# Attention and two MLPs: TensorE takes two attention steps at a time

### What does this kernel compute?

```python
scores = scale * q @ k.T + bias            # B=2, H=8, S=768, D=64
scores = where(is_global | is_local, scores, -1e9)
a = exp(scores - max(scores)); a = a / (sum(a) + 1e-9)
x = (a @ v) as (1536, 512)
h = x @ w_in                               # 512 -> 1024
solu = h * softmax(h)
ln = (solu - mean(solu)) / sqrt(var(solu) + 1e-6) * g_ln
x = ln @ w_out                             # 1024 -> 512
h = x @ moe2_w_in                          # 512 -> 2048
out = (max(h, 0) + alpha * min(h, 0)) @ moe2_w_out
```

### What was edited?

TensorE's loop goes over pairs of steps: the scores of m and m+1, the transposes of m-2, the values of m-4 and m-3, the transposes of m-1. The transposed probabilities get a third buffer, so that the copies wait for the values of three steps back. VectorE's order follows the pairs (maxima of two steps, copies and inverses between them), ScalarE copies the global keys earlier, GpSimd's splits of the weights stand behind other steps, and the first up-projections come behind all scores. One block of filler transposes at the start goes, and the two PSUM banks of the first up-projection are exchanged.

```diff
-    WARM_STEP = (8, 16, 8)
+    WARM_STEP = (8, 16)
-        pT = at("pT", XH + 16384, [P, 2, 2, 2, 2, P])
+        pT = [at(f"pT{n}", off, [P, 2, 2, 2, P]) for n, off in enumerate((XH + 16384, XH + 20480, M2 + 28672))]
-            bank = banks[3 if m % 2 and m < STEPS - 1 else 0]
+            bank = banks[3 if m % 2 else 0]
-        hps = [banks[n][:, :, :].rearrange("p a n -> p (a n)") for n in (3, 0)]
+        hps = [banks[n][:, :, :].rearrange("p a n -> p (a n)") for n in (0, 3)]
# GpSimd
-            IN_AT = {5: 0, 7: 1, 9: 2, 11: 3, 13: 4, 14: 5, 16: 6, 17: 7}
-            X_AT = {19: 0, 20: 1}
+            IN_AT = {4: 0, 5: 1, 7: 2, 9: 3, 11: 4, 13: 5, 15: 6, 17: 7}
+            X_AT = {19: 0, 21: 1}
# TensorE
-            for m in range(STEPS):
+            for m in range(0, STEPS, 2):
                 scores(m)
+                scores(m + 1)
+                if m < 2 * len(WARM_STEP):
+                    keep_busy(WARM_STEP[m // 2])
+                if m >= LAG_T:
+                    transposes(m - LAG_T)
                 if m >= LAG_V:
                     values(m - LAG_V)
-                elif m > 0:
-                    keep_busy(WARM_STEP[m - 1])
+                    values(m + 1 - LAG_V)
                 if m >= LAG_T:
-                    transposes(m - LAG_T)
-                if m == STEPS - 2:
-                    pe.wait_ge(max_done, 4 * m)
-                    pe.wait_ge(wi_ready, 2 * KD)
-                    up(0, 0, parts=range(0, 2))
-                if m == STEPS - 1:
-                    up(0, 0, parts=range(2, 4))
+                    transposes(m + 1 - LAG_T)
+            pe.wait_ge(wi_ready, 2 * KD)
+            pe.wait_ge(max_done, 4 * (STEPS - 1))
+            up(0, 0, parts=range(0, 2))
+            transposes(STEPS - 2)
             values(STEPS - 4)
-            transposes(STEPS - 2)
+            values(STEPS - 3)
+            up(0, 0, parts=range(2, 4))
+            transposes(STEPS - 1)
             pe.wait_ge(max_done, 4 * STEPS)
             up(0, 1, parts=range(0, 2))
-            values(STEPS - 3)
-            transposes(STEPS - 1)
-            up(0, 1, parts=range(2, 4))
             values(STEPS - 2)
             values(STEPS - 1)
+            up(0, 1, parts=range(2, 4))
# the copies into pT, ScalarE (VectorE's alike)
-                wait(act, pv_done, m - 1)
+                wait(act, pv_done, m - 2)
                 act.wait_ge(t_done, m + 1)
-                nc.scalar.activation(pT[0:FIRST_ROWS, m % 2, :, :, :, 0:HALF], ptps[0][0:FIRST_ROWS, :, :, :, :],
+                nc.scalar.activation(pT[m % 3][0:FIRST_ROWS, :, :, :, 0:HALF], ptps[0][0:FIRST_ROWS, :, :, :, :],
# ScalarE
+            evac_p0(STEPS - 2)
             evac_x(STEPS - 4)
+            evac_x(STEPS - 3)
             b_exp(0, 0)
-            evac_p0(STEPS - 2)
-            evac_x(STEPS - 3)
             evac_p0(STEPS - 1)
# VectorE
-            for m in range(STEPS):
+            for m in range(0, STEPS, 2):
                 maxes(2 * m)
                 maxes(2 * m + 1)
                 if m + 1 < H // 2:
                     bias_of(m + 1)
+                if m >= LAG_T:
+                    evac_p1(m - LAG_T)
+                maxes(2 * m + 2)
+                maxes(2 * m + 3)
+                inverses(m)
+                if m + 2 < H // 2:
+                    bias_of(m + 2)
                 if m >= LAG_V:
                     evac_x(m - LAG_V)
+                    evac_x(m + 1 - LAG_V)
                 if m >= LAG_T:
-                    evac_p1(m - LAG_T)
-                inverses(m)
+                    evac_p1(m + 1 - LAG_T)
+                inverses(m + 1)
+            evac_p1(STEPS - 2)
             b_max(0, 0)
-            evac_p1(STEPS - 2)
+            evac_p1(STEPS - 1)
             b_solu(0, 0)
             b_norm(0, 0)
-            evac_p1(STEPS - 1)
```

More of the change, by code:

```diff
@@ L204, in attention_then_two_mlps @@
         g_ops = banks[2][:, 0, 0:P]
-        gps = [banks[n][:, w, :] for n in (3, 0) for w in range(2)]
+        gps = [banks[n][:, w, :] for n in (0, 3) for w in range(2)]
         ops2 = [banks[1 + n // 2][:, n % 2, :] for n in range(CTILES)]
@@ L476, in scores @@
                     pe.wait_ge(pt_zeros_ready, 1)
-                wait(pe, max_done, 4 * (m if m == STEPS - 1 else m - 1))
+                wait(pe, max_done, 4 * (m - 1))
                 for e in range(2):
@@ L520, in values @@
                                                     vw[0:ROWS, par, i, j, D * h:D * (h + 1)],
-                                                    pT[0:ROWS, m % 2, e, j, h, :], start=(h == 0), stop=(h == 1))
+                                                    pT[m % 3][0:ROWS, e, j, h, :], start=(h == 0), stop=(h == 1))
                 last.then_inc(pv_done, 1)
@@ L775, in _ @@
                    .then_inc(first_in[m], 16)
-            nc.scalar.activation(pT[:, :, :, :, :, 0:HALF].rearrange("p a e j h n -> p (a e j h) n"),
-                                 ident[:, 0:1].to_broadcast([P, 16, HALF]), ACT.Copy, scale=0.0)\
-                .then_inc(pt_zeros_ready, 1)
+            for t in pT:
+                last = nc.scalar.activation(t[:, :, :, :, 0:HALF].rearrange("p e j h n -> p (e j h) n"),
+                                            ident[:, 0:1].to_broadcast([P, 8, HALF]), ACT.Copy, scale=0.0)
+            last.then_inc(pt_zeros_ready, 1)
             glob_keys(0)
@@ L814, in _ @@
             for m in range(STEPS):
-                if m % PER_PAIR == PER_PAIR - 1 and m + 1 < STEPS:
-                    glob_keys((m + 1) // PER_PAIR)
+                if m % PER_PAIR == 1 and m + PER_PAIR - 1 < STEPS:
+                    glob_keys(m // PER_PAIR + 1)
                 exps(2 * m)
@@ L1018, in evac_p1 @@
             def evac_p1(m):
-                wait(dve, pv_done, m - 1)
+                wait(dve, pv_done, m - 2)
                 dve.wait_ge(t_done, m + 1)
-                nc.vector.tensor_copy(pT[0:ROWS, m % 2, :, :, :, HALF:P], ptps[1][0:ROWS, :, :, :, :])\
+                nc.vector.tensor_copy(pT[m % 3][0:ROWS, :, :, :, HALF:P], ptps[1][0:ROWS, :, :, :, :])\
                     .then_inc(p1_evac, 1)
```

### What did one profiled run look like?

The page is one execution under the profiler, slowest core; times in us unless marked ns, Lnnn a source line. Parts: engine busy times, 40 slices in busy tenths (PEclk is TensorE's granted clock), DMA queues, the critical chain, the costliest instruction groups (busy, mean ns, idle before and its releaser), DMA issues.

```text
span 491.6 us, 8561 instructions
## 1 busy us (share of the span) xinstructions
PE 483.9 (98%) x3320; PEld 412.7 (84%) x3320; DVE 259.6 (53%) x690; ACT 142.8 (29%) x363; POOL 181.8 (37%) x256
## 2 busy tenths in 40 slices
PE   8999999999999999999999999999999999999997
PEld 7778877889999999989888888888888888888885
DVE  7989976676757575761543443344334333433340
ACT  4878873424323232331111111121111112111112
POOL 4689996999991303034999100000000000000000
PEclk9999999999999999999999999999999999999999
DMA  6887651330000000461000000020000002000002
GB/s 193 258 226 223 174 186 45 141 117 2 1 0 1 1 1 1 147 227 55 0 1 0 2 0 0 1 85 1 0 1 0 0 2 86 1 0 2 0 0 87
DMA packets 17212, 27.92 MB, mean 57 GB/s; under 512 B 1489, under 2 KB 8209, under 8 KB 17169
## 3 DMA queue, kind: packets, MB, share of 16 engines
q1 hardware_dynamic: 16352, 26.95, 17.2%
q10 hardware_dynamic: 816, 0.39, 0.3%
HBM read 24.20 MB, written 3.15 MB: 56 GB/s over the span
## 4 chain that ended last, share of the span: by engine, by line
PE 85%; DVE 5%; POOL 5%; ACT 3%; issue 2%; DVEq 0%; ACTq 0%; POOLq 0%
PE bank L680 27%; PE bank L662 26%; PE bank L560 12%; PE bank L587 12%; POOL pr L414 3%; PE bank L519 2%; ACT pr L709 2%; PE bank L502 2%; PE bank L572 2%; PE bank L485 1%; PE bank L600 1%; POOL wil L375 1%; DVE sb L1005 1%; DVE den L1013 1%; DVE stats L1073 1%
## 5 line engine op out<-in xcount | busy, mean ns | idle before, releaser
L1153 DVE TENSOR_SCALAR gw<-bank,acol 128x512 f32<-128x512 f32 x48 | 36.0, 750 | 158.5 <-PE bank L662 158.5
L861 ACT ACTIVATE gh<-gw 128x512 fp32r<-128x512 f32 x48 | 30.4, 633 | 216.3 <-DVE gw L1155 216.3
L662 PE MATMUL bank<-xh,w1h 128*128 128x512 f32 x192 | 74.9, 390 | 0.0
L662 PE MATMUL bank<-xh,w1l 128*128 128x512 f32 x192 | 74.7, 389 | 0.0
L662 PE MATMUL bank<-xl,w1h 128*128 128x512 f32 x192 | 74.7, 389 | 0.0
L680 PE MATMUL bank<-w2h,gh 128*128 128x512 f32 x192 | 74.7, 389 | 0.0
L680 PE MATMUL bank<-w2l,gh 128*128 128x512 f32 x192 | 74.7, 389 | 0.0
L680 PE MATMUL bank<-w2h,gl 128*128 128x512 f32 x192 | 74.7, 389 | 0.0
L587 PE MATMUL bank<-lnh,woh 128*128 128x256 f32 x192 | 54.4, 283 | 0.2 <-issue 0.2
L587 PE MATMUL bank<-lnh,wol 128*128 128x256 f32 x192 | 54.3, 283 | 0.0
L587 PE MATMUL bank<-lnl,woh 128*128 128x256 f32 x192 | 54.3, 283 | 0.0
(11 more groups left out here) (99 smaller groups left out, 816.3 us busy)
## 6 DMA issues: line engine op xcount, KB each, us to landing
w_raw<-in_moe_w_in SPq DMA_DIRECT2D x4, 1024.0 KB, 7.6
w_raw<-in_moe_w_out SPq DMA_DIRECT2D x4, 1024.0 KB, 9.5
vw<-in_v SPq DMA_DIRECT2D x8, 384.0 KB
out<-ostg SPq DMA_DIRECT2D x12, 256.0 KB, 2.1
qT<-in_q SPq DMA_DIRECT2D x7, 384.0 KB, 4.1
kT<-in_k SPq DMA_DIRECT2D x7, 384.0 KB, 5.0
wi_raw<-in_moe_w_in SPq DMA_DIRECT2D x4, 512.0 KB, 4.5
wo_raw<-in_moe_w_out SPq DMA_DIRECT2D x4, 512.0 KB, 4.6
```

What stands on the lines that cost most here:

```text
L662: last = nc.tensor.matmul(gps[n % 4], w[:, q, kk, P * c:P * (c + 1)], x, start=(kk == 0 and w is w1h and x is hi), stop=(kk == KD - 1 and ...
L861: nc.scalar.activation(gh[n % GRING][:, :], gw[:, n % 2, :], ACT.Copy).then_inc(gh_ready, 1)
L1153: nc.vector.tensor_scalar(dst, src, 0.0, acol[:, f:f + 1], ALU.min, ALU.mult).then_inc(gneg_done, 1)
```

### How long did it take before?

| | |
|---|---|
| time, median of 3 | 493.42 us (493.39 to 493.88) |
| the profiled execution | 493.41 us, span 491.6 us |
| TensorE (PE) busy | 483.9 us, 98%; granted clock 1.0 in every slice |
| VectorE (DVE) / ScalarE (ACT) / GpSimd (POOL) busy | 259.6 / 142.8 / 181.8 us |
| chain that ended last | PE 85%, DVE 5%, POOL 5%, ACT 3%, issue 2% |

### Faster or slower?

About level: a run takes 0.47% more time than it did.

The changed kernel takes 495.76 us (median of 5, 495.5 to 496.34) against 493.42: slower, ratio 1.0047 (95% interval 1.0036 to 1.0058). The forecast was 491.1.

A forecast was written before the change was run, and what follows sets the result against it. TensorE was taken to set the pace: 2.7 + 0.9 + 0.15 - 1.1 - 0.9 = 1.75 us, about 2.2 with the 0.37 us wait gone, so 491.1 us from 493.42, range 489.6 to 493.2.

The forecast's parts named there:

- Scores next to scores and values next to values save 0.3 us a pair: Attention loop on TensorE: a second step adds 0.57 us for scores against 0.73, and 0.88 for values against 1.03.
- Nine pairs give 2.7 us: Attention loop: nine full pairs of steps, each about 0.3 us shorter on TensorE, save 2.7 us.
- The start-up gives 0.9 us: Start of the kernel: scores 2 and 3 together and one filler block fewer save about 0.9 us.
- The splits behind steps 4 and 5 cost 1.1 us: GpSimd's weight splits, one after the other behind steps 4 and 5, make the transposes wait once, costing 1.1 us.
- TensorE waits 0.9 us for the first layer norm: First layer norm takes 9.8 us; TensorE's work before that tile's transposes shrinks from 11.9 to about 8.9: some 0.9 us wait.
- The wait of 0.37 us for GpSimd before the first up-projection goes: Before the first up-projection: TensorE's 0.37 us wait for GpSimd disappears, raising the gain from 1.75 to about 2.2 us.
- The strongest way to the other side: Attention loop: transposes wait 0.6 us for GpSimd's normalising or VectorE's copy in nine pairs, 5.4 us; 496.6 us; slower overall 0.13.
- the tail: End of the attention steps: pairs of values there save 0.15 us.

### Why was the prediction wrong?

**The main cause.** The changed kernel is slower (495.76 against 493.42 us) because in six pairs of steps in a row VectorE's addition of 1e-9 to the softmax sums, an SBUF-to-SBUF instruction over 128x5 numbers, is held until a GpSimd subtraction that works in SBUF has ended: 0.95 us in place of 0.16. VectorE's turn for a pair is 5.80 us with it, its copy of transposed probabilities is late, and TensorE waits 0.50 us for that copy in each of the six. With the addition replaced by a reduction (which leaves the 1e-9 out), which isn't held, and nothing else changed, the kernel took 491.79 us, and a pair 5.23: six pairs at 5.80 - 5.23 = 0.57 are 3.4 us. With GpSimd's subtractions of the first weight left out and the addition kept, it took 491.21, with a wait of 1.01 us for GpSimd gone as well. With VectorE's copy put earlier and the addition kept, it took 497.98. So it is the meeting of the two instructions, not the place of the copy.

This is what the Trainium skill, "SBUF — State Buffer", section "Who interferes with whom", states: a VectorE `tensor_scalar` can run in a mode with two ports, and then it and a GpSimd instruction exclude each other for a whole instruction; a reduction on VectorE never takes part. The traces agree: the addition ended at 57.97 where the subtraction ended at 57.95, and the reduction took 0.15 us inside a subtraction.

**Why in pair after pair.** The two engines start from one event. The reciprocal that ends a pair (54.19 + 0.19) lets GpSimd begin its multiplications at 54.47, followed by the cast at 55.97 and the subtraction at 56.67. The same moment lets VectorE begin two steps' maxima with one copy between them, after which its next addition comes at 57.02, 0.35 us into the subtraction. And as the held addition makes the turn longer for both, they meet in the next pair at the same distance (0.35 or 0.36 us in all six). In the old order the addition met now one GpSimd instruction, now another, now none: it took 0.16 to 1.20 us, 0.29 on average between 20 and 70 us, and in the new order 0.52.

**The steps of the prediction, one by one.**

- "Scores next to scores and values next to values save 0.3 us a pair": right. With the reduction, and so without waits, TensorE's pair took 5.23 us, against 5.54. The Trainium skill, "TensorEngine Tiling (Array Packing)", section "Key Properties", says that a change of the tiling mode drains TensorE; the rows are in line with it, with 0.16 us saved where two steps' scores stand together and 0.15 for values, though no run shows that the drain is the reason.
- "Nine pairs give 2.7 us": this is the step that failed. It let TensorE's own work set the pair. I saw that VectorE was busy 18.13 of 20 us, and called it nearly full, but added up TensorE's gain as if VectorE could follow from 2.77 to 2.6 us a step. Free of held additions, with the reduction, it can (18.21 of 20 us busy at 5.23 us a pair); with them it could not, and the pair became 5.80. The hold was put at nothing, though the trace of the kernel before had it: one addition of 1.20 us, at 32.13, where the shortest took 0.16.
- "The start-up gives 0.9 us": too large. With the reduction in both orders the scores of step 4 started at 17.14 in the new one and at 17.32 in the old, 0.2 us earlier; in the new order the transposes of step 1 waited 0.88 us for VectorE's copy, and the scores of step 3 waited 1.05 us for its maxima.
- "The splits behind steps 4 and 5 cost 1.1 us": right, one wait of 1.01.
- "TensorE waits 0.9 us for the first layer norm": right, 0.93.
- The wait of 0.37 us for GpSimd before the first up-projection goes: right, it is gone. (The terms add up to 1.75 + 0.37 = 2.12 us, which is 491.3; the forecast said 491.1.)
- The strongest way to the other side, a wait in every one of nine pairs for GpSimd's multiplication or VectorE's copy of 0.6 us, 496.6 us: such a wait came, 0.50 us in six pairs, and 495.76 us. But it came from the held addition and not, as I had it, from work that comes in bursts, so that the two times lie so near is in part luck; I had given slower only 0.13.

So without held additions the new order is worth 0.8 us of the 2.3 forecast: with the reduction put into both, the new order took 491.79 us and the old one 492.61. The rows with the reduction nearly give that sum (an estimate): 2.7 us for the pairs, 0.2 for the start-up and 0.15 for the tail, less waits of 1.06 for GpSimd behind the splits, 0.93 for the layer norm, and 0.46 for GpSimd near the start (to 18.98) that I hadn't foreseen, are 0.6. The held addition turned the gain into a loss.

### What carries over to other kernels?

An instruction whose length varies from one occurrence to the next on the same shape (here 0.16 to 1.20 us for 128x5) may be waiting inside its busy time, as here: look at what the other engine finishes at the moment when it ends. Before an order is changed around a nearly full engine, ask which of its small SBUF-to-SBUF instructions the other engine holds (here the addition, not the reciprocal or the reduction), and when they will meet its long ones: two chains that start from one event can meet at the same distance in every turn, as these did in six. A form of the tiny instruction that isn't held can be worth more than the new order: here that exchange gave about 4.0 us in the new order and 0.8 to 1.3 us in the old one.

### What did the runs show of the hardware?

- VectorE's reciprocal over 128x5 numbers, SBUF to SBUF too, took 0.19 us inside a GpSimd subtraction (54.56, within 53.77 to 55.04, with the reduction in the new order), and 0.19 us in each of its 24 places there: it isn't held, while the addition of the same size is.
- The time that an instruction is held counts as busy. VectorE's busy time in a pair was 5.50 us with the addition and 4.72 with the reduction, for the same work:

```profile
45.04:50.26 5.22, 5.22 (x97) 4.68 (x96) 4.72 (x25) 4.54 (x20) 4.89 (x11) 1.00 0.86 221
```
